# An attention-plus-MLP kernel: the order of DVE's weight and x splits, and three other moves around them

**Trace summary.** One profiled execution on the slowest core, in us unless ns is written; L12 is line 12 of the kernel. 1 busy time (PEld: TensorE's weight loads), 2 busy tenths in 40 slices (PEclk: granted clock), 3 DMA queues, 4 the chain that ended last, 5 costly groups with the idle time before them and its releaser, 6 DMA issues.

```text
span 932.0 us, 16713 instructions
## 1 busy us (share of the span) xinstructions
PE 924.0 (99%) x6998; PEld 768.5 (82%) x6998; DVE 506.0 (54%) x992; ACT 347.2 (37%) x623; POOL 144.2 (15%) x151
## 2 busy tenths in 40 slices
PE   8999999999999999999999999999999999999998
PEld 7998888888888888888888888888888888888887
DVE  7887768868876778587222254334343343343332
ACT  5756333324333333333233343243332332332332
POOL 1157211111120211111014441001010010010000
PEclk9999999999999999999999999999999999999999
DMA  9932321112230311200033330100100200100001
GB/s 333 337 115 70 107 93 60 59 59 94 70 105 11 142 60 60 92 1 2 1 119 100 84 105 1 35 34 1 68 1 1 68 1 0 68 1 1 34 0 38
DMA packets 27809, 61.30 MB, mean 66 GB/s; under 512 B 2640, under 2 KB 11600, under 8 KB 27728
## 3 DMA queue, kind: packets, MB, share of 16 engines
q1 hardware_dynamic: 27296, 59.88, 19.1%
q10 hardware_dynamic: 432, 0.30, 0.1%
HBM read 50.72 MB, written 9.44 MB: 65 GB/s over the span
## 4 chain that ended last, share of the span: by engine, by line
PE 94%; issue 2%; DVE 2%; ACT 0%; DMA 0%; POOL 0%; DVEq 0%; POOLq 0%
PE bank L481 31%; PE bank L607 21%; PE bank L520 20%; PE bank L501 16%; PE bank L425 1%; PE bank L396 1%; PE bank L450 1%; PE bank L430 1%; PE bank L457 1%; DVE wts L878 1%; PE bank L533 0%; DMA fqk<-in_qkf 0%; DVE fqk L773 0%; DVE fqk L788 0%; DVE att L825 0%
## 5 line engine op out<-in xcount | busy, mean ns | idle before, releaser
L481 PE MATMUL bank<-xp,wts 128*128 128x512 f32 (+1 forms) x1368 | 310.1, 378 | 1.1 <-DVE xp L866 0.8
L481 PEld LDWEIGHTS bank<-xp,wts 128*128 128x128 f32 x1368 | 241.7, 188 | 46.9 <-DVE xp L866 1.0
L607 PE MATMUL bank<-xp,wts 128*128 128x512 f32 x864 | 211.4, 389 | 0.0
L520 PE MATMUL bank<-hp,wts 128*128 128x512 f32 x846 | 207.0, 389 | 0.0
L607 PEld LDWEIGHTS bank<-xp,wts 128*128 128x128 f32 x864 | 162.2, 188 | 33.6
L520 PEld LDWEIGHTS bank<-hp,wts 128*128 128x128 f32 x846 | 158.8, 188 | 32.9
L678 ACT CAST hp<-hp_raw 128x512 fp32r<-128x512 f32 (+1 forms) x172 | 104.2, 606 | 201.0 <-DVE hp_raw L944 113.1
L965 DVE TENSOR_TENSOR hp_raw<-act_out 128x512 f32<-128x512 f32 x96 | 80.8, 842 | 178.7 <-ACT act_out L754 178.7
L884 DVE TENSOR_TENSOR hp<-hp_raw,hp 128x512 fp32r<-128x512 f32 (+1 forms) x172 | 119.3, 693 | 89.5 <-ACT hp L678 89.2
L501 PE MATMUL bank<-hp,wts 128*128 128x512 f32 (+1 forms) x684 | 160.0, 378 | 0.0
L501 PEld LDWEIGHTS bank<-hp,wts 128*128 128x128 f32 x684 | 120.9, 188 | 22.8
(11 more groups left out here) (68 smaller groups left out, 566.5 us busy)
## 6 DMA issues: line engine op xcount, KB each, us to landing
fqk<-in_qkf SPq DMA_DIRECT2D x24, 512.0 KB, 5.1
vn<-in_vt SPq DMA_DIRECT2D x24, 288.0 KB, 5.2
wts_raw<-in_w SPq DMA_DIRECT2D x12, 576.0 KB, 11.5
fqk<-in_qkf SPq DMA_DIRECT2D x24, 260.0 KB, 4.1
fqk<-in_qkf SPq DMA_DIRECT2D x24, 256.0 KB, 3.3
wts_raw<-in_w SPq DMA_DIRECT2D x16, 384.0 KB, 3.7
x2d<-x2s SPq DMA_DIRECT2D x6, 768.0 KB, 5.1
xp_raw<-x2d SPq DMA_DIRECT2D x6, 768.0 KB, 4.3
```

Of the source, the lines that this page charges most:

```text
L481: mm = nc.tensor.matmul(banks[bank][:, 0:tokens.size], wts[:, slot, wpart, bass.ts(t, P)], xp[c % 2][:, xpart, t, tokens], start=(i == 0), ...
L520: mm = nc.tensor.matmul(banks[ACC2[t]][:], wts[:, 2 * j + 1, wpart, bass.ts(t, P)], hp[(N1 + m) % HS][:, hpart, :], start=(j == 0 and i == 0),
L607: mm = nc.tensor.matmul(banks[UP2[m % 4]][:], wts[:, 2 * j, wpart, bass.ts(t, P)], xp[g % 2][:, xpart, t, :], start=(i == 0), stop=(i == 3 ...
```

**Old kernel.**

| | before |
|---|---|
| time, median of 3 (us) | 936.58 (936.14 to 936.58) |
| profiled execution, its own time (us) | 936.47 |
| span of its trace (us) | 932.0 |
| TensorE matmul busy | 924.0 us, 99% |
| VectorE (DVE) busy | 506.0 us, 54% |
| ScalarE (ACT) busy | 347.2 us, 37% |
| GpSimd (POOL) busy | 144.2 us, 15% |
| granted TensorE clock | 1.0 of full in the whole span |
| chain that ended last | PE 94%, issue 2%, DVE 2% |

**Reference program.**

```python
# q, k, v, f_logit: (4, 8, 768, 48); d_model 384, d_ff 1536 (MLP1) and 2048 (MLP2), 3072 tokens
for t in range(S):
    state = f[:, :, t, :, None] * state + np.einsum('bhd,bhe->bhde', k[:, :, t], v[:, :, t])
    y[:, :, t] = np.einsum('bhd,bhde->bhe', q[:, :, t], state)
...
xn = x / rms * rms_g
g = xn @ w_gate
x = (g * sigmoid(g) * (xn @ w_val)) @ w_out_1
...
h = np.maximum(x @ w_in, 0.0)
out = (h * h) @ w_out_2
```

**Patch.** Five edits. (1) x of units 3 and 6 is turned and split one gap sooner (28 to 27, 57 to 56). (2) Where the x of a unit is due in the first gap of the next step, VectorE's weight split of this step moves behind it (`gives_way`); with the gaps as they are this is one split, that of step 8 (slice 0). (3) The two fillers right before MLP1 go. (4) The two halves of `turn_blocks` are at moments 4 and 5 rather than 5 and 6; for unit 7 the split of x stands before its half. (5) k of unit 1 is multiplied with its decay on GpSimd rather than on VectorE, and the first two `least_decay` move from before MLP1 to unit 1's moment 4.

```diff
-        places = {2: (10, 15, 19), 3: (21, 24, 28), 4: (31, 34, 38), 5: (42, 45, 49), 6: (52, 54, 57), 7: (58, 60, 63)}
+        places = {2: (10, 15, 19), 3: (21, 24, 27), 4: (31, 34, 38), 5: (42, 45, 49), 6: (52, 54, 56), 7: (58, 60, 63)}
...
+        def gives_way(n):
+
+            return any(at == 5 for u, at in windows(3 * n + 3))
...
             new_state(1)
-            keep_clock(2)
             for n in range(N1):
...
                     if at == 4 and u + 1 < UNITS:
                         gate_q(u + 1)
+                        if u == 1:
+                            least_decay(0)
+                            least_decay(1)
                         least_decay(u + 1)
-                    if at >= 5 and by_blocks(u + 1) and u + 1 < UNITS:
-                        turn_blocks(u + 1, range(2 * (at - 5), 2 * (at - 5) + 2))
-                    if at == 5 and u >= LEAD:
+                    if at == 5 and u == 2 * B - 1:
+                        split_x(u)
+                    if 4 <= at <= 5 and by_blocks(u + 1) and u + 1 < UNITS:
+                        turn_blocks(u + 1, range(2 * (at - 4), 2 * (at - 4) + 2))
+                    if at == 5 and u >= LEAD and u != 2 * B - 1:
                         split_x(u)
...
             inverse(1)
-            gate_k(1)
             decay_over_end(1)
...
             second_state(1)
-            least_decay(0)
-            least_decay(1)
             for n in range(N1):
                 c, tokens, j = step(n)
                 attention(3 * n)
+                if n > 0 and split_in(n - 1) is not None and gives_way(n - 1):
+                    split_w1(split_in(n - 1))
...
                 attention(3 * n + 2)
-                if split_in(n) is not None:
+                if split_in(n) is not None and not gives_way(n):
                     split_w1(split_in(n))
...
             part_decays(0)
+            gate_k(1)
             part_decays(1)
             rstd(0)
```

**Forecast.** The prediction took TensorE's matmuls, 924 of 932 us, to bound the kernel. It summed 0.5 us (fillers) and 0.4 us (step 10) to 0.9 us, so 936.6 becomes 935.7 us, range 934.6 to 937.0.

**Outcome.** The edit hardly moved the run time (-0.16%).

| | before | after |
|---|---|---|
| time, median of 22 runs each (us) | 936.58 (935.51 to 937.17) | 935.17 (934.52 to 935.89) |
| ratio, 95% interval | | 0.9984 (0.9979 to 0.999) |
| profiled execution: its time, span (us) | 936.47, 932.0 | 934.78, 930.6 |
| TensorE matmul busy (us) | 924.0 | 922.8 |

A forecast was written before the change was run, and what follows sets the result against it.

The forecast's parts named there:

- TensorE sets the end: Whole kernel: TensorE bounds the time, its matmuls filling 924 of the 932 us.
- Once MLP1 runs it waits only twice, so at most 1.1 us can be won behind its start: TensorE after MLP1's start: waits of 0.8 us (x of unit 3) and 0.3 us (split weight slice) cap the gain.
- The 0.3 us at the other weight slice: TensorE's wait in MLP1 for a split weight slice other than slice 0: 0.3 us, expected to stay.
- The block turns move within VectorE's slack and change nothing: VectorE's block turns of k, 2.5 us a half: moving them a gap sooner was to win nothing.
- The feared counterpart: Strongest way to slower: earlier half turns wait for GpSimd's k, delaying hidden products 0.3 us in 16 units; 941 us.
- Fillers out: 0.5 us: Ahead of MLP1: without the fillers, the first native product starts about 0.5 us sooner, counted as gain.
- k's product off VectorE wins nothing by itself: Ahead of MLP1: the 0.65 us leaving VectorE precede a norm waiting for GpSimd's power, so no gain by themselves.
- x of unit 3 first: 0.4 of the 0.8 us at step 10: Step 10: with x ahead of the weight split, a 0.4 us hidden product leaves the chain, winning back 0.4 us.

**Why the prediction was right, and where its sum was not.**

The forecast was 935.7 us, no change beyond 0.2%; measured were 935.17 us, 1.41 us (0.15%) less than before. The main cause of the gain is the block turns of k, which VectorE now makes one gap sooner, and the forecast had put them at nothing. With them alone the kernel took 935.74 us against 936.45 us before, ratio 0.999 (0.9981 to 0.9999), and its trace is 0.94 us ahead, in four steps of some 0.24 us (gains and losses in traces are told here by the starts of the same activations of ScalarE in both, less the difference in the landing of the first loads).

1. **TensorE sets the end: right.** It is busy 99% of the span before and after, and each part of the gain showed up as a step in the starts of its products.

2. **"Once MLP1 runs it waits only twice, so at most 1.1 us can be won behind its start": this step failed.** The number was not exceeded: net, 0.66 us were won there. But it took idle time as the measure of waiting. TensorE also waited where the modelled span of the matmul before it covered the wait: in the kernel before, the new state of units 9, 13, 17 and 21 started 0.69 or 0.70 us behind the first scores matmul, against 0.51 or 0.52 us where k was ready. The second half of VectorE's block turn ended 0.54 to 0.56 us behind the start of these scores (at 142.95 us for unit 9, the new state following at 143.10 us); in the twelve other units from 8 on it ended at least 0.65 us ahead of them. With the turns a gap sooner it ended 1.27 us or more ahead in all, and the four read 0.51 or 0.52 us. Likewise 24 native matmuls ahead of the turning of x of unit 1 took 3.22 us before and 2.99 us once VectorE's chain ended sooner. The 0.3 us at the other weight slice, which the forecast left as they were, are gone in the trace after; TensorE had lost that time three steps earlier, where ScalarE waited 0.46 us for a load.

3. **"The block turns move within VectorE's slack and change nothing": wrong for the same reason**, and 0.94 us of the gain. VectorE was busy only 54% of the span, but what counts is the order in which it delivers: the turned k came too late in one unit of four. The feared counterpart, turns waiting for k from GpSimd and holding up the hidden products, which would have led to 941 us, did not come: with this edit alone the trace has no lasting step backwards.

4. **"Fillers out: 0.5 us": right at the start of MLP1, wrong as a gain.** Without the fillers (the matmuls whose results nobody reads, ahead of MLP1) alone the kernel took 936.41 us, ratio 1.0001 (0.9992 to 1.001). The first native product came 0.53 us sooner, and two steps later all but 0.02 us was given back: TensorE then waited 0.37 us for a hidden product at the end of a gapless chain of VectorE.

5. **"k's product off VectorE wins nothing by itself": wrong.** With k of unit 1 on GpSimd and the two least_decay (small operations of VectorE) later, alone, the trace was some 0.46 us ahead from step 7 on (the time, 936.27 us, is too close to tell). Half of it is k's product and came at the start of MLP1: GpSimd's power, on which the norm of unit 0 waits, took 0.56 us rather than 0.81 us once VectorE's gate of q had ended before it. The other half is the chain of VectorE of point 4, which the two least_decay had held up by 0.34 us; this split of the two is read from rows, no run has one of them alone. With the fillers out as well 0.50 to 0.53 us were won, and 0.59 us in the changed kernel, so the forecast's 0.5 us for the start was met, but by the other of the two edits.

6. **"x of unit 3 first: 0.4 of the 0.8 us at step 10": mis-sized, 0.16 us.** Alone, this edit moved the trace by 0.16 us. The hidden product that left the chain had held it up by only 0.33 us from start to start, since operations of VectorE overlap in the trace, and x, now ahead of the weight split, waited another 0.14 us for ScalarE's half of its own split. The idle time in the list of waits fell by far more than was won: the 0.8 us went, and 0.29 us at the turning of x of unit 3, which now waits for its norm, came.

7. **The other edited x was not weighed at all.** The forecast said nothing of x of unit 6. One gap sooner TensorE reaches its turning before VectorE has the norm and waits 0.58 us; by the scores of the next unit it is 0.83 us later than with x in its old gap, 0.38 us come back because k of that unit is then copied in time, and against the kernel before the trace loses 0.43 us there. Put back to its old gap, the changed kernel's trace ends 0.45 us further ahead; its time, 934.96 against 935.17 us, agrees in sign but does not resolve it.

Summed from the traces: 0.59 (start of MLP1) + 0.15 (step 10) - 0.43 (unit 6) + 0.94 (block turns) = 1.25 us. The two profiles were another 0.17 us apart ahead of all of this, in the landing of the first loads, which varied by up to 0.6 us between profiles of the kernels tried. The medians differ by 1.41 us, with an interval from 0.9 to 2.0 us. That the forecast of 0.9 us came near was luck: 0.25 us too much at step 10 and an overlooked loss of 0.43 us stood against an overlooked gain of 0.94 us, and the 0.5 us at the start came from another edit than the one they were given to.

What stays open is how much taking the fillers out adds once VectorE is relieved (between nothing and 0.12 us was read), and everything of 0.1 us or less. The parts other than the block turns are read from traces alone; the times do not resolve them.

**What to carry to other kernels.**

Idle time bounds what can be won only if waits are visible in it. On a pipelined engine, compare the distance between the starts of the same two instructions over all repetitions: here the one unit in four whose distance was 0.70 rather than 0.52 us had a wait, whatever the busy share said. And when two engines take turns in setting the pace, undo or do each edit alone and difference the start times of one repeated instruction between the traces: gains of 0.2 us that no timing resolves then stand out as steps, and losses inside a net gain too. Count both from a row behind the first loads: their landing alone shifted the profiles here against one another by up to 0.6 us.

**What the runs showed of the hardware.**

GpSimd's power on one element per partition took 0.81 us where VectorE's multiply of two SBUF tensors (14.82 to 15.51 us) overlapped it, and 0.56 us where the multiply had ended by then (14.28 to 14.97 us, the power from 14.95 us), with the same 0.56 us in the run with k's product and the two least_decay moved alone. These spans are not only the profile's account of GpSimd: VectorE's norm, which needs the power, started 0.03 us behind its end in each. The Trainium skill, "SBUF — State Buffer", section "Who interferes with whom", states that a VectorE instruction with two SBUF inputs contends with a GpSimd instruction that reads SBUF, and that the port pair which they share is an exclusive lock. The trace fits it: before, the power ended 0.42 us behind the end of the multiply.

That it was blocked, and not slowed throughout, shows in the powers of later units, which fell beside VectorE's scan, also with two inputs in SBUF. Two of them in the trace before, each the scan and then the power:

```profile
21.52 1.22 DVE L788 TENSOR_TENSOR_SCAN fqk<-fqk,restart 128x512 f32<-128x512 f32 x1
21.80 1.29 POOL L999 TENSOR_TENSOR ms<-ms,neghalf 128x1 f32<-128x1 f32 x1 [5.87 <-ACT ms L648]
```
```profile
91.21 1.23 DVE L788 TENSOR_TENSOR_SCAN fqk<-fqk,restart 128x512 f32<-128x512 f32 x1
92.13 0.65 POOL L999 TENSOR_TENSOR ms<-ms,neghalf 128x1 f32<-128x1 f32 x1 [3.31 <-ACT ms L648]
```

The first began 0.28 us behind the start of its scan and took 1.29 us, the second 0.92 us behind it and took 0.65 us; both ended some 0.35 us behind the end of the scan. So did the two others of this trace that began beside a scan (1.10 us at 33.98 us, 1.50 us at 61.03 us). The other way round nothing was lost: in the run without the fillers a power began at 21.82 us and took 0.55 us, and the scan that began 0.15 us behind it took 1.21 us, as the others did. A lock held for the whole span of the power would have kept that scan until 22.37 us, so here the measurement does not bear the lock out.
